# Who rounds and who splits the x operands of the second layer: GpSimd and VectorE in place of ScalarE and GpSimd

### What is the reference?

```python
attn = softmax(q_chunk @ k_chunk.T / sqrt(64));  x = attn @ v_chunk       # 4608 tokens x 512
h = x @ w_in                                                             # 512 -> 2048
x = np.where(h > 0, h, np.exp(np.minimum(h, 0)) - 1) @ w_out              # 2048 -> 512
gate = 1.0 / (1.0 + np.exp(-(x @ w_gate)))                               # 512 -> 1536
val = x @ w_val
return (gate * val) @ w_out2                                             # 1536 -> 512
```

### Which lines change?

GpSimd makes the rounded parts of the operands (`tensor_copy`) and waits itself for the product that frees each. VectorE makes the low parts (`split_op`), for the first span in the last tile of the first layer, for the others between its sums of products 8 to 13 of each span's last pair. ScalarE has no part in it any more.

```diff
@@ GpSimd @@
                 nc.gpsimd.tensor_tensor(t4, b21, t2, ALU.subtract).then_inc(t_ready, 1)
+                pool.wait_ge(t_ready, 4 * (span + 1))
                 for j in range(NOPS):
-                    pool.wait_ge(op_hi_ready, NOPS * span + j + 1)
-                    nc.gpsimd.tensor_tensor(x_op[:, j, 1, :, :], op_source(j), x_op[:, j, 0, :, :].bitcast(F32),
-                                            ALU.subtract).then_inc(op_lo_ready, 1)
+                    if span > 0:
+                        pool.wait_ge(product_done, 2 * NOPS * FP * span - NOPS + j + 1)
+                    else:
+                        pool.wait_ge(y_done, FB1 * (TILES - 1) + 6)
+                    nc.gpsimd.tensor_copy(x_op[:, j, 0, :, :], op_source(j)).then_inc(op_hi_ready, 1)
@@ ScalarE @@
-            def round_op(span, j):
-                act.wait_ge(t_ready, 4 * (span + 1))
-                nc.scalar.activation(x_op[:, j, 0, :, :], op_source(j), ACT.Copy).then_inc(op_hi_ready, 1)
...
-                    if last and t in OPS_AT:
-                        act.wait_ge(y_done, FB1 * tile + 6)
-                        round_op(0, OPS_AT[t])
...
-                    if new_ops:
-                        act.wait_ge(y_loaded, 16 * (span + 2))
-                        for j in range(NOPS):
-                            act.wait_ge(product_done, 2 * NOPS * n + NOPS + j + 1)
-                            round_op(span + 1, j)
@@ VectorE @@
+                    if last and t in OPS_AT:
+                        split_op(0, OPS_AT[t])
...
+            OPS_AT = {16 + 2 * j: j for j in range(NOPS)}
+
+            def split_op(span, j):
+                dve.wait_ge(op_hi_ready, NOPS * span + j + 1)
+                nc.vector.tensor_tensor(x_op[:, j, 1, :, :], op_source(j), x_op[:, j, 0, :, :].bitcast(F32),
+                                        ALU.subtract).then_inc(op_lo_ready, 1)
...
+                    new_ops = p == FP - 1 and not last
...
                     add_product(u2[:, :], first_product, n, 8)
+                    if new_ops:
+                        split_op(span + 1, 0)
                     dve.wait_ge(product_done, 2 * NOPS * n + 10)
                     nc.vector.tensor_tensor(value[:, 0, :], gates[:, 0, :], product(9), ALU.mult).then_inc(dve_read, 1)
+                    if new_ops:
+                        split_op(span + 1, 1)
                     add_product(u3[:, :], first_product, n, 10)
+                    if new_ops:
+                        split_op(span + 1, 2)
                     dve.wait_ge(dve_read, 11 * n + DVE_READ[10])
                     add_product(value[:, 1, :], u3, n, 11)
+                    if new_ops:
+                        split_op(span + 1, 3)
                     add_product(value[:, 2, :], first_product, n, 12)
+                    if new_ops:
+                        split_op(span + 1, 4)
                     add_product(value[:, 3, :], u2, n, 13)
+                    if new_ops:
+                        split_op(span + 1, 5)
+                        split_op(span + 1, 6)
                     multiply(n, 1)
```

More of the change, by code:

```diff
@@ L436, in moe1_tile @@
                         round_w1(ROUNDED_EARLY + f)
-                    if last and t in OPS_AT:
-                        act.wait_ge(y_done, FB1 * tile + 6)
-                        round_op(0, OPS_AT[t])
-            OPS_AT = {16 + 2 * j: j for j in range(NOPS)}
             def product(m):
@@ L472, in evacuate_z, with moe2_span @@
                     nc.scalar.activation(z_rows[:, g, :], bank[g][:, :], ACT.Copy).then_inc(z_evac_act, 1)
-            def moe2_span(span, first=False, last=False):
+            def moe2_span(span, first=False):
                 for p in range(FP):
                     n = FP * span + p
-                    new_ops = p == FP - 1 and not last
                     copy_first_product(n, 0)
@@ L530, in _ @@
             moe2_span(0, first=True)
-            with act.Fori(1, SPANS - 1) as span:
+            with act.Fori(1, SPANS) as span:
                 moe2_span(span)
-            moe2_span(SPANS - 1, last=True)
             round_a(FP * SPANS - 1, FP - 1, 2)
@@ L627, in evacuate_z, with moe2_span @@
                 nc.vector.tensor_copy(z_rows[:, g, :], bank[g][:, :]).then_inc(z_evac_dve, 1)
-            def moe2_span(span, first=False):
+            OPS_AT = {16 + 2 * j: j for j in range(NOPS)}
[3 more added lines that the diff above has]
+                                        ALU.subtract).then_inc(op_lo_ready, 1)
+            def moe2_span(span, first=False, last=False):
                 for p in range(FP):
                     n = FP * span + p
+                    new_ops = p == FP - 1 and not last
                     evacuating = p == 1 and not first
@@ L685, in _ @@
             moe2_span(0, first=True)
-            with dve.Fori(1, SPANS) as span:
+            with dve.Fori(1, SPANS - 1) as span:
                 moe2_span(span)
+            moe2_span(SPANS - 1, last=True)
             split_a(FP * SPANS - 1, FP - 1, 2)
```

### What did one profiled run look like?

The page is one execution under the profiler, slowest core; times in us unless marked ns, Lnnn a source line. Parts: engine busy times, 40 slices in busy tenths (PEclk is TensorE's granted clock), DMA queues, the critical chain, the costliest instruction groups (busy, mean ns, idle before and its releaser), DMA issues.

```text
span 1719.1 us, 26345 instructions
## 1 busy us (share of the span) xinstructions
PE 1689.7 (98%) x10248; PEld 1478.7 (86%) x10248; DVE 851.5 (50%) x1368; ACT 504.2 (29%) x885; POOL 315.0 (18%) x244
## 2 busy tenths in 40 slices
PE   7999999999999999999999999999999999999999
PEld 6888888888888888888899989989989998998998
DVE  6455465655655554544343454444455435335444
ACT  4432332323332323323322232232232232223222
POOL 4343223223221220001220040040031014003000
PEclk9999999999999999999999999999999999999999
DMA  9033333322323230001384455455446444543540
GB/s 355 32 114 135 111 120 103 140 92 98 113 98 134 99 118 24 24 0 61 128 330 178 146 192 207 148 190 208 148 161 223 147 164 171 201 171 128 208 171 37
DMA packets 42095, 241.84 MB, mean 141 GB/s; under 512 B 4032, under 2 KB 4032, under 8 KB 30656
## 3 DMA queue, kind: packets, MB, share of 16 engines
q1 hardware_dynamic: 41472, 240.14, 38.6%
q10 hardware_dynamic: 576, 1.05, 0.2%
HBM read 193.99 MB, written 47.19 MB: 140 GB/s over the span
## 4 chain that ended last, share of the span: by engine, by line
PE 95%; DVE 2%; issue 1%; ACT 0%; DMA 0%; DVEq 0%; SPq 0%; ACTq 0%
PE banks L743 62%; PE banks L830 30%; PE banks L724 1%; PE banks L704 1%; PE banks L711 1%; DVE value L613 1%; DVE a_ring L618 1%; DMA qk_in<-in_qk 0%; PE banks L765 0%; DVE u L607 0%; ACT a_ring L463 0%; ACT x_hi L504 0%; DVE rowsum_eps L557 0%; ACT stage L490 0%; ACT weights L372 0%
## 5 line engine op out<-in xcount | busy, mean ns | idle before, releaser
L830 PE MATMUL banks<-x_op,ring 128*128 128x384 f32 x3024 | 546.4, 338 | 14.6 <-DVE u L607 14.0
L830 PEld LDWEIGHTS banks<-x_op,ring 128*128 128x128 f32 x3024 | 533.9, 190 | 23.1 <-POOL x_op L365 12.5
L743 PE MATMUL banks<-act_hi,weights 128*128 128x512 f32 x1152 | 358.3, 392 | 0.0
L743 PE MATMUL banks<-x_hi,weights 128*128 128x512 f32 x1136 | 354.7, 393 | 0.7 <-DVE act L593 0.7
L743 PE MATMUL banks<-wo,a_ring 128*128 128x512 f32 x1296 | 308.0, 391 | 0.0
L743 PEld LDWEIGHTS banks<-wo,a_ring 128*128 128x128 f32 x1296 | 242.3, 188 | 48.0
L743 PEld LDWEIGHTS banks<-act_hi,weights 128*128 128x128 f32 x1152 | 213.9, 188 | 43.2
L743 PEld LDWEIGHTS banks<-x_hi,weights 128*128 128x128 f32 x1136 | 210.1, 188 | 45.6 <-DVE act L593 0.9
L607 DVE TENSOR_TENSOR u<-first_product,banks 128x384 f32<-128x384 f32 x144 | 79.7, 554 | 330.9 <-PE banks L830 330.2
L743 PE MATMUL banks<-act_lo,weights 128*128 128x512 f32 x576 | 224.6, 390 | 0.0
L743 PE MATMUL banks<-x_lo,weights 128*128 128x512 f32 x568 | 221.6, 390 | 0.0
(11 more groups left out here) (63 smaller groups left out, 1043.7 us busy)
## 6 DMA issues: line engine op xcount, KB each, us to landing
ring<-gv_scratch SPq DMA_DIRECT2D x72, 1792.0 KB, 7.3
gv_scratch<-prep_parts SPq DMA_DIRECT2D x24, 896.0 KB, 4.3
qk_in<-in_qk SPq DMA_DIRECT2D x36, 512.0 KB, 5.2
y_scratch<-stage SPq DMA_DIRECT2D x9, 1024.0 KB, 5.0
y_in<-y_scratch SPq DMA_DIRECT2D x6, 1536.0 KB, 6.9
raw<-in_w SPq DMA_DIRECT2D x16, 512.0 KB, 12.8
v_rows<-in_v SPq DMA_DIRECT2D x32, 256.0 KB, 2.7
out<-z_rows SPq DMA_DIRECT2D x5, 1536.0 KB, 11.2
```

The costliest lines, as they stand in the source:

```text
L743: last = nc.tensor.matmul(dst, stationary, moving, start=start and j == 0, stop=stop and j == 2)
L830: last = nc.tensor.matmul(dst, w_parts[:, a, :], x_parts[:, b, :], start=BEGINS[j] and k == 0 and i == 0, stop=k == KH - 1 and i == 2, ski ...
```

### What were the times without the change?

| | |
|---|---|
| time, median of 3 runs | 1723.55 us (1722.45 to 1723.75) |
| the profiled execution: its own time, its span | 1721.1 us, 1719.1 us |
| PE busy | 1689.7 us (98%) |
| DVE busy | 851.5 us (50%) |
| ACT busy | 504.2 us (29%) |
| POOL busy | 315.0 us (18%) |
| chain that ended last | PE 95%, DVE 2%, issue 1% |
| `x_op` hi on ACT, 42 operations of 128x768 | median 847 to 850 ns |
| `x_op` lo on POOL, 42 operations of 128x768 | median 1856 to 2146 ns |

### What was predicted before the run?

TensorE, busy 98% of the span, was taken to bound the kernel. Per boundary 4.6 us gained, less 1.4 and some 0.5, leaves 2.7; five times, 13 us, giving 1710.5 us, range 1705.5 to 1717.

### Faster or slower?

The edit hardly moved the run time (+0.33%).

| | before | after |
|---|---|---|
| time, median | 1722.45 us (9 runs) | 1727.54 us (9 runs) |
| profiled execution: its span | 1719.1 us | 1726.5 us |
| weight loads' waits at the boundaries, put down to GpSimd | 12.5 us in 4 | none |
| the same, put down to "issue" | 0.2 us | 15.9 us, of which 3 of 5.1 to 5.5 us |
| instruction packets in DMA queue 14 | 14 | 30 |

The ratio of after to before is 1.0033, 95% interval 1.0023 to 1.0044: slower by 0.3%, where 0.7% faster was forecast.

A forecast was written before the change was run, and what follows sets the result against it.

The forecast's parts named there:

- nothing else of the change lies on the path: At the five span boundaries: only TensorE's wait and low clock, some 4.6 us each, 23 us together, were taken to count.
- VectorE to have caught up when product 3 needs its bank: At the start of each new span: VectorE's sums are done in time, so the 3.1 us wait and low clock vanish.
- the 3.1 us waits for GpSimd: At each of five boundaries TensorE waits 3.1 us because GpSimd's seven low parts run late; forecast to vanish.
- VectorE's sums hold products 11 to 13 back: In a span's last pair: sums stand between the splits and free TensorE's banks late, about 1.4 us together.
- a net gain of 13 us: Over five boundaries: each 4.6 less 1.4, less some 0.5, gives 2.7 us; five times, 13 us.
- One operand, a cast and a split that exclude each other: Before each boundary: GpSimd's cast about 0.80 us and VectorE's split about 0.9 us, together about 1.7 us.
- The clock's cost: After each boundary's wait: granted clock averages 0.72 over 5.5 us, costing about 1.5 us more; forecast to vanish.
- the 2.5 us that it set aside for signals and small waits: At the boundaries: some 0.5 us each deducted from the gain for signals and small remaining waits.
- The rival that it named: Cast-split steps cost 2.5 us, sums hold TensorE 4 us, late VectorE delays product 3: about 1728 us; chance of slower 0.06.

### Why was the prediction wrong?

**Direction and size.** The prediction was 1710.5 us, 0.7% faster; the kernel took 1727.54 us, 0.33% slower (ratio 1.0033, interval 1.0023 to 1.0044).

**The main cause.** After the change VectorE fetches its loop's code again at each of its three jumps back in the second layer, and TensorE waits for it: about 19 us in all. The loop body grew from 267 to 281 instructions and its head moved from instruction 422 to 436. At each jump VectorE stood still for 5.6 us on average (16.9 us in three) while its instruction packets came (30 in the whole kernel, against 14 before), and TensorE, whose product 3 needs a bank that VectorE must read, stood still for 5.1 to 5.5 us and then worked at a lowered clock (0.59 in the stretch behind the second wait). With VectorE's spans written out, so that nothing jumps back, the same work took 1708.10 us (ratio to the kernel before 0.9923, interval 0.9903 to 0.9943): the difference to 1727.54, 19.4 us, is what the loop costs. (Written out, a span of VectorE also needs fewer instructions, 163 in place of 281, since its counts are constants; that alone is not the cause, since the waits also went with all 281 in place.) With 64 instructions put ahead of the loop and its body left as it was, the three waits were gone as well and the kernel took 1713.89 us, a weight-load wait of 5.1 us at the one passage through the added code included. With the last span taken into the loop, four jumps made four waits and 1733.84 us. With only the last span of the kernel before written out behind its loop, the time stayed at 1721.42 us (ratio 0.9990): code behind a loop is not the cause.

**Step that failed: "nothing else of the change lies on the path".** The prediction let the change act only through the operands of each new span and gave VectorE's jump back no term. It expected VectorE to have caught up when product 3 needs its bank; VectorE had, and then had no code to run. The prediction priced what the engines compute and not the code that they read. The diff shows it: seven operations with their register updates more in a loop body, and more instructions ahead of it. The trace of the kernel before gives no price for it: between 1100 and 1600 us, with its jumps back, queue 14 has no packet at all.

**The sum came near where it spoke of the operands, in part by offsetting errors.** It expected that the 3.1 us waits for GpSimd vanish; none is left. It expected that VectorE's sums hold products 11 to 13 back by 1.4 us together; at the boundary of 1274 to 1281 us they do by 0.46 + 0.48 + 0.50 = 1.44 us. It expected a net gain of 13 us (five times 2.7); without the fetches it is 1722.7 - 1708.1 = 14.6 us.

**Which terms were off.** One operand, a cast and a split that exclude each other, was put at 1.7 us; with a sum beside it, it took 1.50 us. A cast took 0.83 us alone and up to 1.55 us beside the splits, a split 0.95 us alone and 1.11 us beside the casts, and neither engine has a gap at this pace. The page "SBUF — State Buffer" of the Trainium skill, section "SBUF: two separate sides", states that VectorE with two SBUF inputs and a GpSimd operation that reads SBUF exclude each other. The trace agrees in the main: in the kernel before 384-column operations of VectorE took 2.16 us beside GpSimd's subtractions and 0.55 us alone. The clock's cost was put at 1.5 us for each of five boundaries of the kernel before, 7.5 us in all, read from the last one alone. In stretches of 9 us around the first two the granted clock is 1.00, around the last three 0.81, 0.63 and 0.81:

```profile
1003.00:1012.00 9.00, 6.22 (x34) 5.71 (x33) 6.14 (x9) 2.82 (x6) 2.19 (x2) 1.00 0.53 175
1143.00:1152.00 9.00, 6.18 (x34) 5.73 (x33) 6.01 (x8) 2.03 (x5) 2.80 (x2) 1.00 0.52 176
1284.00:1293.00 9.00, 6.18 (x27) 5.93 (x26) 4.61 (x6) 1.74 (x4) 2.07 (x1) 0.81 0.53 175
1426.00:1435.00 9.00, 6.18 (x20) 6.13 (x20) 3.85 (x5) 1.42 (x3) 1.99 (x2) 0.63 0.51 175
1569.00:1578.00 9.00, 6.20 (x27) 6.01 (x27) 4.65 (x7) 1.95 (x4) 1.94 (x1) 0.81 0.00 0
```

The 24 weight loads behind the wait took 4.12, 4.17, 5.71, 6.96 and 5.54 us. So the clock cost nothing at two boundaries, 1.6, 2.8 and 1.4 us at the others and 5.8 us in all: that the last boundary was near the mean of the five is luck. From run to run the cost varies too: the kernel before took 1718.1 to 1724.3 us in 19 runs, at mean clocks from 0.998 down to 0.994. With 15.6 us for the five waits, 5.8 us for the clock and 7.2 us for the products held back (five times 1.44), the sum gives 14.2 us, near the 14.6 us measured, and nothing is left of the 2.5 us that it set aside for signals and small waits.

**The rival that it named had the time (1728 us) and not the mechanism.** It wanted steps of 2.5 us and a late VectorE. The steps took 1.50 us, and VectorE was through in time and then had no instructions. That its figure is the measured one is luck.

**Why the same layout did not hurt the kernel before.** With 14 instructions more ahead of the loop and 14 more in it, the kernel before has the loop of the changed one, number for number, and its queue 14 moves 35 packets. It takes 1720.18 us, ratio 0.9994. There the first two packets of a jump come at 1285.2 and 1285.5 us, under VectorE's last three operations of the turn, which last 6.4 us (to 1288.6 us) because GpSimd's subtractions hold them up. The change removed that delay (the same three operations take 1.5 us in the changed kernel) and let the y load, which starts when the last low part is made, begin at 1284.44 us, just before the jump. Both uncover the fetch: with the y load put off, the wait at a jump fell from 5.6 to 3.4 us and the time to 1722.70 us. So the cause has two halves: a fetch that the new code layout brings, and a cover for it that the change itself took away. The first half and the part of the y load were each shown by a run of their own; that the shorter queue of VectorE uncovers the rest is read from the two timelines and was not tested by itself. With the y load put off the 16 DMA engines were nearly idle in a wait (8.1% busy), so the remaining 3.4 us are not other traffic; what they consist of stays open.

**Why moving the body helps.** The changed body of 281 instructions was fetched again from instruction 436 on and was not from 500 on; the body of 267 was not from 422 on. The page "Runtime: NRT & Kernel Launch" of the Trainium skill, section "Instruction fetch mechanics", states that an engine's code store holds two blocks of 16 KiB (256 instructions each) for most engines, and that a taken branch to a target outside of that window forces a fetch. The three cases agree with that rule only if a block begins between instructions 437 and 460 of VectorE's stream: then the body from 436 on lies in three blocks and the other two bodies in two. Counted from the first instruction of the built program, 436 to 716 lies in two blocks and 500 to 780 in three, the wrong way round. Where the blocks begin and how large they are no run here shows; the packets of queue 14 are of about 8 KB (0.25 MB in 30).

### What carries over to other kernels?

When a change adds instructions to a hardware loop, or ahead of it, count that engine's instructions in the body and compare the packets of the instruction queues before and after: a wait put down to "issue" at the first instruction of a loop turn, with such packets beside it, was here a code fetch. Writing the loop out, or moving its head, is a one-line test. Here the first turned 0.3% slower into 0.8% faster, the second into 0.45% faster. Ask too what had hidden such a cost: an engine that gets done earlier may arrive at its jump with nothing to cover the fetch, and the load that it sets free can make the fetch longer.

### What did the runs show of the hardware that was not expected?

- A jump back to code that is no longer held cost VectorE 5.6 us on average (at most 5.9) with a 1536 KB load in flight and 3.4 us without (10.3 us in three; 3.3 us at a jump behind which no such load follows). It was free where the first two packets came under 6.4 us of VectorE's last operations before the jump.
- Moving an unchanged body of 281 instructions by 64 took 30 packets to 15 and all three waits away. Only these two places were tried with it.
- With the y load in flight the second packet came 3.1 us behind the first, without it 1.4 us and in the kernel before with the same layout 0.3 us.
- 64 wait instructions on a count long reached, between two operations of VectorE, left a gap of 5.6 us in front of the next operation, with the y load in flight there as well; whether it is the waits or a fetch (one instruction packet came in it) was not separated.
